# Routing tables built on one engine, and one expert's weights asked for later

## The edit

There are three edits. GpSimd's multiplication of `in_unit` with the numbers of the blocks is done by VectorE, ahead of the row tables. The first layer's 20 row tables are made by 4 operations of 5 blocks (NT is 5, J is 20); the second layer's stay 20 operations. SyncE waits for both gate stores (16 counts each) before it asks for the 13th expert's weights.

```diff
@@ -539,6 +539,8 @@
                     if following < 2 * E:
                         end = sp.value_load(tab[l][0:1, e + 1:e + 2], min_val=1, max_val=MAXUS[l] - 1)
                         sp.wait_ge(y_done[l], end)
+                        if l == 0 and e == E - 1:
+                            sp.wait_ge(gates_stored, 32)
                         if l == 0 and e < E - 1:
 
                             sp.wait_ge(xrow_loaded[l], end * 16 + 32)
@@ -621,9 +623,6 @@
 
             for l in range(2):
 
-                pool.wait_ge(units_made[l], 1)
-                pool.tensor_tensor(id_hot[l][:, :, 0, :], in_unit[l], block_of[:, :].unsqueeze(2).to_broadcast([P, J, MAXUS[l]]),
-                                   ALU.mult).then_inc(blocks_named[l], 1)
                 if l == 0:
                     pool.wait_ge(x_stored, X_STORES)
                 else:
@@ -1058,9 +1057,19 @@
                                         row_idx[:, 0:MAXUS[l]].unsqueeze(1).to_broadcast([P, J, MAXUS[l]]),
                                         ALU.is_equal).then_inc(units_made[l], 1)
                 rlink(nc.vector.scalar_tensor_tensor(lo[:, :], hi[:, :], -n, pos[:, :], ALU.mult, ALU.add))
-                for j in range(J):
-                    nc.vector.tensor_scalar(row_hot[l][:, j, :], row_idx[:, 0:UNIT[l]], lo[:, j:j + 1], None,
-                                            ALU.is_equal).then_inc(hots_made[l], 1)
+                dve.wait_ge(units_made[l], 1)
+                nc.vector.tensor_tensor(id_hot[l][:, :, 0, :], in_unit[l], block_of[:, :].unsqueeze(2).to_broadcast([P, J, MAXUS[l]]),
+                                        ALU.mult).then_inc(blocks_named[l], 1)
+                if l == 0:
+                    for j in range(0, J, NT):
+                        nc.vector.tensor_tensor(row_hot[0][:, j:j + NT, :],
+                                                lo[:, j:j + NT].unsqueeze(2).to_broadcast([P, NT, UNIT[0]]),
+                                                row_idx[:, 0:UNIT[0]].unsqueeze(1).to_broadcast([P, NT, UNIT[0]]),
+                                                ALU.is_equal).then_inc(hots_made[0], NT)
+                else:
+                    for j in range(J):
+                        nc.vector.tensor_scalar(row_hot[1][:, j, :], row_idx[:, :], lo[:, j:j + 1], None,
+                                                ALU.is_equal).then_inc(hots_made[1], 1)
 
                 of_unit = slice(0, UNIT[l])
                 dve.wait_ge(sorted_[l], 1)
```

## The program it belongs to

```python
# first layer: rows with x @ w_skip > 0 alone are computed
e_idx = np.argmax(xc @ w_gate, axis=1)
for e in range(E):
    mask = e_idx == e
    h = np.maximum(xc[mask] @ w1[e], 0.0)
    y[mask] = gate_w[mask, None] * (h @ w2[e])
out[do_compute] = xc + y
# second layer: every row, routed by cosine similarity
xn = x / (np.linalg.norm(x, axis=-1, keepdims=True) + 1e-06)
expert_idx = np.argmax(xn @ en.T / tau, axis=1)
for e in range(E):
    mask = expert_idx == e
    h = np.maximum(x[mask] @ w1[e], 0.0)
    out[mask] = gate_w[mask, None] * (h @ w2[e])
```

## The kernel as it stood

| what | before |
|---|---|
| median of 3 runs | 738.23 us (736.4 to 738.46) |
| the profiled execution's own time | 738.4 us |
| its span in the trace | 736.7 us |
| PE (TensorE matmul) busy | 674.8 us, 92% |
| DVE (VectorE) busy | 254.2 us, 35% |
| ACT (ScalarE) busy | 262.3 us, 36% |
| POOL (GpSimd) busy | 147.2 us, 20% |
| hand-over into the first layer: last logits to first full unit | 260 to 286 us |
| hand-over into the second layer | 377 to 405 us |

### Its profile

How to read it: one execution, slowest core, us unless ns; L and a number is a source line. 1 busy time by engine, 2 the same in 40 slices (tenths; PEclk the granted TensorE clock), 3 DMA queues, 4 the chain that set the end, 5 groups by cost and what they waited for, 6 DMA issues and landing times.

```text
span 736.7 us, 13720 instructions
## 1 busy us (share of the span) xinstructions
PE 674.8 (92%) x4974; PEld 479.4 (65%) x4974; DVE 254.2 (35%) x749; ACT 262.3 (36%) x715; POOL 147.2 (20%) x142
## 2 busy tenths in 40 slices
PE   5999999999999948999923999999999999999993
PEld 3666666666666635666612777677667767776771
DVE  4666766776675672333336000010010001000100
ACT  4776666767665382333320111111111111111110
POOL 4112132221211013333321111111111111111111
PEclk9999999999999968999965899999999999999998
DMA  6457476565521705999975010101576010101100
GB/s 131 95 157 175 111 213 161 129 170 160 141 62 49 255 11 172 393 384 382 374 240 193 29 43 29 43 18 39 193 294 254 11 43 22 37 29 37 33 23 14
DMA packets 108974, 98.44 MB, mean 134 GB/s; under 512 B 76616, under 2 KB 81752, under 8 KB 108928
## 3 DMA queue, kind: packets, MB, share of 16 engines
q1 hardware_dynamic: 97088, 86.89, 37.0%
q0 software_dynamic: 5200, 10.58, 4.8%
q10 hardware_dynamic: 6640, 0.34, 0.6%
HBM read 89.82 MB, written 12.62 MB: 139 GB/s over the span
## 4 chain that ended last, share of the span: by engine, by line
PE 85%; DMA 6%; DVE 3%; issue 2%; ACT 2%; POOLq 0%; POOL 0%; ACTq 0%; DVEq 0%
PE out_ps L1436 20%; PE pS L1423 16%; PE out_ps L1254 8%; PE ring L1227 6%; PE pS L1193 6%; PE ring L1423 5%; PE out_ps L1467 4%; PE pS L1447 3%; PE pS L1213 3%; PE ring L1265 2%; PE ring L1384 2%; DMA lg_mid<-lrow,past_ids 2%; PE ring L1174 2%; DMA x_mid<-gate_pairs 1%; PE ring L1275 1%
## 5 line engine op out<-in xcount | busy, mean ns | idle before, releaser
L1436 PE MATMUL out_ps<-w,probs 128*128 128x512 f32 x272 | 119.5, 592 | 0.0
L814 ACT ACTIVATE probs<-pS 128x256 f32<-128x256 f32 x66 | 25.4, 385 | 235.1 <-PE pS L1423 235.1
L1423 PEld LDWEIGHTS pS<-probs,w 128*128 128x128 f32 x816 | 95.6, 195 | 8.7 <-issue 7.7
L1423 PE MATMUL pS<-probs,w 128*128 128x128 f32 x816 | 95.8, 278 | 0.7 <-ACT probs L780 0.7
L1436 PEld LDWEIGHTS out_ps<-w,probs 128*128 128x128 f32 x272 | 50.4, 190 | 56.9 <-issue 56.9
L702 ACT COPY pT<-ring 128x384 f32<-128x384 f32 (+2 forms) x128 | 58.0, 493 | 71.6 <-PE ring L1227 70.7
L1149 DVE TENSOR_SCALAR pT<-out_ps,this_gate 128x512 f32<-128x512 f32 x22 | 16.5, 750 | 191.2 <-PE out_ps L1436 191.2
L726 ACT ACTIVATE probs<-pS,nmax 128x128 f32<-128x128 f32 (+3 forms) x128 | 66.1, 532 | 3.7 <-DVE nmax L930 2.7
L930 DVE TENSOR_REDUCE nmax<-pS 128x2 f32<-128x256 f32 (+1 forms) x64 | 51.2, 821 | 45.1 <-PE pS L1201 35.1
L613 POOL DMA_INDIRECT probs<-x_mid,next_ids x34 | 34.0, 1000 | 146.2 <-PE ring L1384 134.3
L1254 PE MATMUL out_ps<-pT,w 128*64 128x128 f32 (+3 forms) x896 | 60.6, 271 | 0.8 <-DVE w L921 0.8
(11 more groups left out here) (231 smaller groups left out, 899.0 us busy)
## 6 DMA issues: line engine op xcount, KB each, us to landing
w<-in_moe_w_dram SPq DMA_DIRECT2D x104, 512.0 KB, 8.7
x<-in_moe_w_dram SPq DMA_DIRECT2D x24, 512.0 KB, 9.5
x_mid<-x SPq DMA_DIRECT2D x8, 640.0 KB, 5.8
w<-in_q_dram SPq DMA_DIRECT2D x32, 128.0 KB, 2.5
w<-in_v_dram SPq DMA_DIRECT2D x32, 128.0 KB, 2.5
w<-in_k_dram SPq DMA_DIRECT2D x30, 128.0 KB, 2.5
probs<-x_mid,next_ids POOLq DMA_INDIRECT x34, 3.4
w<-in_q_dram SPq DMA_DIRECT2D x16, 32.0 KB, 2.6
```

Source lines behind the costliest of these rows:

```text
L1423: last = nc.tensor.matmul(h_ps[f // 2][:, f % 2 * U:(f % 2 + 1) * U], w1_sb[n][:, c, f * P:(f + 1) * P], xT[:, c, :], start=c == 0, stop=c ...
L1436: last = nc.tensor.matmul(y_ps[:, :], hT[:, f, :], w2_sb[n][:, f, :], start=f == 0, stop=f == FC - 1)
```

## Forecast, written ahead of the run

TensorE was taken to wait, in both layers' hand-over, for the first gather of rows. About 3 us lost in the second layer and 0.6 us won in the first sum to +2.4 us; forecast 740.4 us, range 737.2 to 742.2.

## On the chip

New time over old: 1.0035, so close to no change.

The changed kernel takes 740.78 us (median of 17 runs, 738.92 to 742.54) against 738.06 us (median of 17, 736.4 to 739.46) before. The ratio is 1.0035, 95% interval 1.0026 to 1.0043: about 2.6 us slower. The profiled execution of the changed kernel took 739.62 us with a span of 737.9 us, 1.2 us more than before; it is one of the shorter ones of its kernel.

What follows compares the result with a forecast made beforehand.

Steps and rivals of the forecast that it cites:

- the moved weight stream lands on the gather for which TensorE waits: Second layer's hand-over: weights, asked for near 394, 12 us later than before, are in full stream when the first gather starts.
- The price of the gather under the stream: Second layer's first gather, 128 rows: 6.5 us instead of 3.39, from 6.1 us for 64 rows under such a stream.
- The long gate store: Second layer: store takes 9.85 us, only 0.9 us hang on it alone; undisturbed it should land in about 4.7 us.
- The step on the tables of the second layer: VectorE's block table adds about 0.7 us ahead of the row tables; ids near 398.8, gather starts near 399.7, about as before.
- the forecast 3: Second layer's hand-over: about 3 us lost by the first gather under the weight stream.
- The step on the first layer: First layer's hand-over: ids some 1.4 us earlier, most eaten by the second gather behind the logits' store; 0.6 us counted.

## Review

### Why the prediction was right, and where two of its terms were not

The forecast was 740.4 us, from a sum of +2.4 us (on the 738.23 us that stood ahead of it the sum makes 740.6); the measured ratio says 2.6 us (1.9 to 3.2). The forecast itself lies just over 0.3% above before, yet it gave more chance to a change within 0.3% (0.48) than to one beyond (0.41). The measured 0.35%, with its interval from 0.26 to 0.43%, does not settle between the two.

**The main cause is the one forecast: the moved weight stream lands on the gather for which TensorE waits.** The second layer's first gather took 3.39 us before, with the DMA free, and 6.35 us in the changed kernel, with the 13th expert's 4 MB in stream from 394.4 to 406.8 us. With the later request put alone into the kernel before, the gather took 6.62 us and the kernel 1.0046 times as long (1.0033 to 1.006). With the two edits of the tables alone, the gather took 3.36 us and the ratio was 0.9995 (0.9983 to 1.0006). With the request moved further back, behind that gather, it took 3.46 us and the ratio was 0.9994 (0.9985 to 1.0003). So neither the tables nor the lateness of the weights costs time beyond these intervals; the overlap does.

**The price of the gather under the stream was sized well.** The forecast took 6.5 us from gathers of half as many rows that had run under such a stream (6.1 us). The measured 6.35 and 6.62 us for 128 rows are little more for twice the rows. The size was not a sure one: with the request behind the first gather, the second gather of 128 rows ran under the same stream and took 8.2 us. The Trainium skill, "DMA: Bandwidth & Descriptors", section "Issuing engines are not separate DMA queues", says that transfers started by different engines run on the same 16 DMA engines and interleave. The trace agrees on the interleaving: the gather, asked for by GpSimd in the middle of SyncE's stream, lands at 404.35 us, before the stream is over.

**The long gate store was rightly read as nearly free.** It took 9.85 us in the chain before and 5.3 us in the changed kernel, but the ids were there only 0.9 us before it landed. The chain names the wait that ended last; what a shorter one is worth is told by the next to end.

**The step on the tables of the second layer failed.** It said that the block table on VectorE would put the ids back by about 0.7 us, so that the gather would start as before. The ids came 0.20 us earlier after the gate store's issue (8.55 us, before 8.75), because the 20 row tables took 3.34 us instead of 4.18: in the kernel before, the first of them had stood still while GpSimd made the block table (last section). With the store's end out of the way too, the gather started 1.06 us earlier (9.59 us after the store's issue, before 10.65). By the traces, then, the gather lost 2.96 us and the start won 1.06, and 1.90 of the forecast 3 remain up to the gather's landing.

**The step on the first layer failed in size.** Of the 1.4 us that the ids would come earlier (its own terms, 4.46 less 2.9, make 1.56; 1.48 measured) it kept 0.6. Nothing was kept: TensorE turned the second unit at 285.49 us, before at 285.36. The gather before that turn landed at 285.44 us, before at 285.31, and at 284.7 to 285.3 in the traces of the three other kernels that keep GpSimd's order (one with the old tables, two with the new). By its own premises, a gather behind a store whose start does not move, nothing was to be kept; the 0.6 came from no row. The cause given, the store of logits ahead of the second gather, holds: with the gather put ahead of that store, it took 2.6 us instead of 6.1 and TensorE went on 2.41 us earlier. Yet even so the kernel was no faster (ratio 1.004 against before, the changed kernel 1.0035). In that trace the layer's last scatter of logits was issued earlier, into the end of the weights' stream, and took 4.71 us instead of 2.00.

**What stays open.** The two misses have opposite signs, 1.06 us won that was not forecast and 0.6 us not won that was, so part of the nearness is luck. The traces account for 1.82 us in the second hand-over (2.17 us with the later request alone), and the ratios say 2.6 (3.4). The lower ends of the intervals are 1.9 and 2.4 us, so the traces leave a part of the loss unexplained. The middle of the first layer differs by up to 1.7 us between single traces (93.96 to 95.67 us, the kernel with the moved gather aside). The two longest, 95.51 and 95.67 us, are of the two kernels with the old tables; whether the tables win there is not shown, since with them alone the ratio was 0.9995.

### What to carry to other kernels

A bulk transfer moved out of the way of one small transfer goes somewhere: before moving it, see which small transfer with a waiter comes next in the place where it will run. Here the right place was one gather further on, where TensorE had some 10 us of matmuls to cover a gather of 8.2 us. That took the loss away; a gain over the kernel before is not shown. And a step in the chain of waits is worth only its lead over the next condition of the same wait, here 0.9 of 9.85 us.

### What the runs showed of the hardware

VectorE's first row table waited for GpSimd. In the kernel before, GpSimd's block table ran from 393.14 to 394.23 us, and the first of VectorE's row tables, issued at 393.18, took until 394.28 (timelines of the kernel before, of GpSimd and then of VectorE's first row table alone):

```profile
393.14 1.09 POOL L625 TENSOR_TENSOR pT<-pT,block_of 128x540 bf16<-128x540 bf16 x1 [12.18 <-DVE pT L1057]
...
393.18 1.10 DVE L1062 TENSOR_SCALAR t_both<-row_idx,lo 128x128 bf16<-128x128 bf16 x1
```

In the first layer too one row table took 1.68 us beside a block table of GpSimd that took 1.69. Over both layers of the kernel before, the shortest table took 227 ns, the median one 241 and the longest 1684:

```profile
L1062 DVE TENSOR_SCALAR t_both<-row_idx,lo x40: 227/241/1684, 269.4 to 397.1; 128x64 bf16<-128x64 bf16 x20, 128x128 bf16<-128x128 bf16 x20
```

With the block table on VectorE, a row table of the second layer takes 0.25 us, by all 20 of the changed kernel:

```profile
L1071 DVE TENSOR_SCALAR t_both<-row_idx,lo x20: 248/251/251, 393.1 to 396.2; 128x128 bf16<-128x128 bf16 x20
```

(minimum, median and maximum in ns). So the work given to GpSimd had not run beside VectorE's: VectorE stood still for some 0.85 us (1.10 less 0.25), longer than it now takes to make the table itself (0.72 us). The Trainium skill, "SBUF — State Buffer", section "SBUF: two separate sides", describes the SBUF ports that VectorE and GpSimd share as an exclusive lock: of a GpSimd operation and a VectorE operation that runs in a two-port mode or reads two SBUF inputs, the one that starts first holds the ports for the whole instruction while the other blocks. These rows agree; no run here shows in which mode the row tables ran.
